# The last pair of an attention stage: an earlier load for the next stage, another order on ScalarE, and a check moved between two masks

**Trace summary.** One profiled execution on the slowest core, in us unless ns is written; L12 is line 12 of the kernel. 1 busy time (PEld: TensorE's weight loads), 2 busy tenths in 40 slices (PEclk: granted clock), 3 DMA queues, 4 the chain that ended last, 5 costly groups with the idle time before them and its releaser, 6 DMA issues.

```text
span 812.9 us, 16288 instructions
## 1 busy us (share of the span) xinstructions
PE 775.4 (95%) x5378; PEld 722.7 (89%) x5378; DVE 688.3 (85%) x1249; ACT 593.1 (73%) x1210; POOL 313.5 (39%) x378
## 2 busy tenths in 40 slices
PE   5998998789889999999999999999999999999998
PEld 4877777679879999999999999999999999999988
DVE  4998998589999888988889888988898888988854
ACT  4776776478878776887678767886778677867743
POOL 5999999222223222332233322332333232323211
PEclk8999999899999999999999999999999999999999
DMA  8899999410000010001000100010001000000000
GB/s 181 202 229 233 227 237 231 108 46 0 30 2 1 11 40 1 10 11 40 0 10 10 39 10 0 10 39 10 0 10 39 10 0 10 10 10 1 10 21 30
DMA packets 113686, 42.96 MB, mean 53 GB/s; under 512 B 102128, under 2 KB 111472, under 8 KB 113648
## 3 DMA queue, kind: packets, MB, share of 16 engines
q1 hardware_dynamic: 110848, 33.04, 17.0%
q0 software_dynamic: 2800, 9.45, 4.0%
HBM read 33.04 MB, written 9.44 MB: 52 GB/s over the span
## 4 chain that ended last, share of the span: by engine, by line
PE 65%; DVE 11%; SPq 9%; ACT 7%; issue 5%; DMA 2%; POOL 0%; ACTq 0%; DVEq 0%; POOLq 0%
PE h_ps L1040 18%; PE acc_ps L1066 17%; PE y_ps L1022 12%; PE z_ps L1084 12%; SPq L218 6%; SPq L232 2%; DVE work L1284 2%; PE z_ps L1094 2%; DVE rec L1276 2%; DVE den L1272 2%; ACT rec L1173 1%; ACT g_hi L1163 1%; DVE den L1289 1%; ACT rec L1175 1%; DMA work<-in_alpha_dram 1%
## 5 line engine op out<-in xcount | busy, mean ns | idle before, releaser
L1223 POOL TENSOR_TENSOR g_lo<-work,g_hi 128x384 fp32r<-128x384 f32 x128 | 130.8, 1022 | 401.4 <-ACT g_hi L1163 401.4
L1040 PE MATMUL h_ps<-x,w 128*128 (+1 forms) x1143 | 224.7, 340 | 5.9 <-DVE work L1294 4.3
L1066 PE MATMUL acc_ps<-g_hi,w 128*128 128x384 f32 x768 | 218.4, 338 | 2.3 <-POOL g_lo L1223 2.3
L1040 PEld LDWEIGHTS h_ps<-x,w 128*128 128x128 f32 x1143 | 200.4, 188 | 12.3 <-DVE work L1294 8.4
L1066 PEld LDWEIGHTS acc_ps<-g_hi,w 128*128 128x128 f32 x768 | 141.2, 188 | 2.8 <-POOL g_lo L1223 2.8
L1135 ACT ACTIVATE h<-h_ps 128x384 f32<-128x384 f32 x128 | 61.7, 482 | 98.8 <-PE h_ps L1040 98.7
L1066 PE MATMUL acc_ps<-g_lo,w 128*128 128x384 f32 x384 | 129.6, 338 | 0.0
L1289 DVE SCALAR_TENSOR_TENSOR den<-h,ncoef,den 128x384 f32<-128x384 f32 x128 | 78.6, 614 | 39.8 <-ACT den L1138 38.9
L1084 PE MATMUL z_ps<-w,x 128*128 128x512 f32 x396 | 99.9, 397 | 2.4 <-DVE lnT L1306 2.4
L1022 PE MATMUL y_ps<-w,lnT 128*128 128x384 f32 x528 | 99.9, 338 | 0.0
L1163 ACT ACTIVATE g_hi<-work 128x384 fp32r<-128x384 f32 x128 | 68.1, 532 | 38.3 <-DVE work L1284 35.1
(11 more groups left out here) (139 smaller groups left out, 1132.9 us busy)
## 6 DMA issues: line engine op xcount, KB each, us to landing
work<-in_alpha_dram SPq DMA_DIRECT2D x32, 144.0 KB, 3.7
chunks_qin<-in_q_dram SPq DMA_DIRECT2D x32, 144.0 KB, 3.2
chunks_kin<-in_k_dram SPq DMA_DIRECT2D x32, 144.0 KB, 3.8
chunks_vin<-in_v_dram SPq DMA_DIRECT2D x16, 288.0 KB, 4.2
wstage<-in_moe_w_in_dram POOLq DMA_DIRECT2D x9, 512.0 KB, 4.8
attention_out<-solu SPq DMA_DIRECT2D x64, 72.0 KB, 2.3
out_dram<-ysb SPq DMA_DIRECT2D x24, 192.0 KB, 1.8
x<-attention_out SPq DMA_DIRECT2D x7, 576.0 KB, 3.9
```

What stands on the lines that cost most here:

```text
L1040: mm = nc.tensor.matmul(h_ps[:, s % 2, 0:TT], w1[:, wz, kc, s * P:(s + 1) * P], xs[:, xz, kc, :], start=(n == 0), stop=(n == 3 * KC - 1))
L1066: mm = nc.tensor.matmul(acc_ps[:, dc, 0:TT], w2[:, wz, f, dc * P:(dc + 1) * P], rhs, start=(f == 0 and n == 0), stop=(f == FC1 - 1 and n = ...
L1223: nc.gpsimd.tensor_tensor(g_lo[:, 1 - o, :], gate[:, 1 - o, :], g_hi[:, 1 - o, :].bitcast(F32), ALU.subtract).then_inc(glo_done, 1)
```

**Starting point.**

- median of 3 runs: 814.25 us (813.9 to 814.34)
- the profiled execution, its own time: 814.97 us
- span from its first to its last instruction: 812.9 us
- TensorE busy share of the span: 95%
- VectorE, ScalarE, GpSimd: 85%, 73%, 39%
- attention stage, to the end of the copy of y(15): about 165 us of the span

**Computes.**

```python
for t in range(S):                      # q, k, v, alpha: (4, 8, 768, 48)
    state = alpha[:, :, t, :, None] * state + np.einsum('bhd,bhe->bhde', k[:, :, t], v[:, :, t])
    y[:, :, t] = np.einsum('bhd,bhde->bhe', q[:, :, t], state)
x = y as 3072 tokens of 384
h = x @ w_in                            # 384 -> 2048
g = (a0 + a1 h + a2 h^2 + a3 h^3) / (1 + |b0||h| + |b1| h^2 + 1e-6)
x = g @ w_out                           # 2048 -> 384
...                                     # a second such layer with h * softmax(h), a norm, and w_out2
```

**Change tried.** SP issues the load of x0 in body 15, between the store of y(13) and the load of v(15). The waits for the k and alpha side stay (a_turned, range_seen); the wait for the stores now counts those up to y(12) and stands ahead of the store of y(13). ACT makes the high parts of x0 at the end of body 15, ahead of its copy of y(14); in body 16 it starts with the squares of v(15). DVE makes the check of bounds in body 16 between its two masks, and the verdict right after the second mask. PE makes the counting matmul ahead of the chunk products of k and v, into the tile turn_k in place of ring.

```diff
@@ sync body @@
-            if i_is(n, NPAIR):
-                wait_alone(sp, a_turned, NPAIR * 2, carrier)
-                wait_alone(sp, range_seen, NPAIR, carrier)
-                wait_alone(sp, att_stored, (NPAIR - 2) * 64, carrier)
-                first_tokens(sp, scratch, over)
...
+            if i_is(n, NPAIR - 1):
+                wait_alone(sp, att_stored, (NPAIR - 3) * 64, carrier)
             if not isinstance(n, int) or n >= 2:
                 wait_alone(sp, y_copied, n - 1, carrier)
                 store(n - 2)
+            if i_is(n, NPAIR - 1):
+                wait_alone(sp, a_turned, NPAIR * 2, carrier)
+                wait_alone(sp, range_seen, NPAIR, carrier)
+                first_tokens(sp, scratch, over)
@@ tensor body @@
                 pe.wait_ge(ktok_ready, n)
+                if i_is(n, NPAIR):
+                    pe.wait_ge(tally, 6)
+                    nc.tensor.matmul(turn_k[0:1, 0, 0:1], okay[:, 4:5], ones[:], start=True, stop=True).then_inc(counted, 1)
                 pe.wait_ge(v_loaded[p], (i + o) * 16)
                 wait(pe, y_copied, m)
...
-                if i_is(n, NPAIR):
-                    pe.wait_ge(tally, 6)
-                    nc.tensor.matmul(ring[0:1, 0, 0:1], okay[:, 4:5], ones[:], start=True, stop=True).then_inc(counted, 1)
@@ scalar body: squares_of_v(n, p, loads) has the two waits and the one activation that stood at L431 to L437 @@
             if i_is(n, NPAIR):
-                act.wait_ge(x0_loaded, 16)
-                act.wait_ge(k_turned, NPAIR)
-                act.wait_ge(ksq_seen, NPAIR)
-                for kc in range(over.x.shape[3]):
-                    nc.scalar.activation(over.x[:, 0, HI, kc, :], ..., ACT.Copy).then_inc(over.xhi_done, 1)
+                squares_of_v(n, p, i + o)
...
-            if stage2(n):
-                (squares of v, as before)
+            if stage2(n) and stage1(n):
+                squares_of_v(n, p, i + o)
+            if i_is(n, NPAIR - 1):
+                act.wait_ge(x0_loaded, 16)
+                act.wait_ge(q_turned, NPAIR)
+                act.wait_ge(ksq_seen, NPAIR)
+                for kc in range(over.x.shape[3]):
+                    nc.scalar.activation(over.x[:, 0, HI, kc, :], ..., ACT.Copy).then_inc(over.xhi_done, 1)
             if stage2(n):
                 act.wait_ge(y_done, n)
@@ vector body @@
                 mask(0, 4)
+            if i_is(n, NPAIR):
+                tally_bounds()
...
                 mask(4, NC)
-
+            if i_is(n, NPAIR):
+                judge()
+            if stage2(n):
                 dve.wait_ge(m_done, n)
@@ tally_bounds() is what stood at L514 to L524 behind the bodies, judge() what stood at L525 and L526, reading turn_k @@
```

More of the change, by code:

```diff
@@ L386, in scalar, with squares_of_v @@
     def scalar(act):
+        def squares_of_v(n, p, loads):
+            act.wait_ge(v_loaded[p], loads * 16)
+            if stage1(n):
+                act.wait_ge(ksq_seen, n + 1)
+            else:
+                act.wait_ge(vsq_seen, n - 1)
+            nc.scalar.activation(junk[:, 0:2 * NC * D], vin[:, p].rearrange("p j c d -> p (j c d)"), ACT.Square,
+                                 accum_out=seen[:, 4, bass.ds(n - 1, 1)]).then_inc(vsq_seen, 1)
         def body(n, o, i):
@@ L390, in body @@
             if i_is(n, NPAIR):
-                act.wait_ge(x0_loaded, 16)
-                act.wait_ge(k_turned, NPAIR)
-                act.wait_ge(ksq_seen, NPAIR)
-                for kc in range(over.x.shape[3]):
-                    nc.scalar.activation(over.x[:, 0, HI, kc, :], x0_of(over.work, *over.x.shape[3:])[:, kc, :],
-                                         ACT.Copy).then_inc(over.xhi_done, 1)
+                squares_of_v(n, p, i + o)
             if stage1(n):
@@ L429, in body @@
                                      accum_out=seen[:, 3, bass.ds(n, 1)]).then_inc(ksq_seen, 1)
-            if stage2(n):
[L431 to L437, removed]
+            if stage2(n) and stage1(n):
[5 more added lines that the diff above has]
+                for kc in range(over.x.shape[3]):
+                    nc.scalar.activation(over.x[:, 0, HI, kc, :], x0_of(over.work, *over.x.shape[3:])[:, kc, :],
+                                         ACT.Copy).then_inc(over.xhi_done, 1)
             if stage2(n):
@@ L502, in body, with tally_bounds, judge @@
                                         ALU.mult).then_inc(kp_ready, 1)
+        def tally_bounds():
+            dve.wait_ge(range_seen, NPAIR)
+            dve.wait_ge(qsq_seen, NPAIR)
+            dve.wait_ge(ksq_seen, NPAIR)
+            dve.wait_ge(vsq_seen, NPAIR)
+            nc.vector.tensor_reduce(ext[:], seen[:], AX.X, ALU.max).then_inc(tally, 1)
+            dve.wait_ge(tally, 1)
+            nc.vector.tensor_scalar(okay[:, 0:1], ext[:, 0:1], RECIPROCALS_MAX, None, ALU.is_le).then_inc(tally, 1)
+            for x, top in ((1, HIGH_MAX), (2, SQUARES_MAX), (3, SQUARES_MAX), (4, SQUARES_MAX)):
+                dve.wait_ge(tally, 1 + x)
+                nc.vector.scalar_tensor_tensor(out=okay[:, x:x + 1], in0=ext[:, x:x + 1], scalar=top, in1=okay[:, x - 1:x],
+                                               op0=ALU.is_le, op1=ALU.mult).then_inc(tally, 1)
+        def judge():
+            dve.wait_ge(counted, 1)
+            nc.vector.tensor_scalar(fits[:], turn_k[0:1, 0, 0:1], P - 0.5, None, ALU.is_ge).then_inc(over.judged, 1)
         def mask(first, end):
@@ L512, in vector @@
         iterations(dve, body)
[L514 to L526, removed]
     return Programs(sync, gpsimd, tensor, scalar, vector)
```

**Outcome.** New time over old: 0.9963, so close to no change.

| | before | changed |
|---|---|---|
| median | 814.4 us (14 runs, 811.22 to 817.17) | 811.07 us (14 runs, 808.4 to 815.23) |
| ratio, 95% interval | | 0.9963 (0.9945 to 0.9982) |
| profiled execution, its own time | 814.97 us | 809.14 us |
| span | 812.9 us | 807.1 us |

The two profiled executions differ by 5.8 us, more than the medians do. With 14 runs a side the times of one kernel spread over 6 to 7 us; the first three of before, within 0.44 us, had not shown that.

The account below looks back on a forecast made before the run. The last body was taken as bound by the load of x0; 2.61 + 2.45 + 0.35 - 0.20 = 5.2 us off gave 809.8 from the profiled execution, 809.05 from the median, so 809.4 us, range 808.4 to 812.0.

Parts of the forecast that it names:

- the base of 814.25: Median of the kernel before; taking the forecast gain of 5.2 us from it gives 809.05 us.
- Part 1: Body 15: x0 issued 1.35 us sooner and landing in 3.9 us, so first_h starts 2.61 us earlier.
- Part 2: Last body, TensorE: idle of 2.76 us shrinks to some 0.16, the clock is kept; gain 2.45 us.
- rival 1: TensorE's clock falls all the same from some idle left; gain only 2.6 us, 811.65; chance 0.18.
- Part 3: Body 16: counting matmul ahead of chunk products loses 0.2 us, L324 right behind L316 gains 0.35 us.
- Part 4: ScalarE's new order behind the wait for x0: copy of y(14), squares of v(15), ktok; all hidden, squares by 0.3 us.
- The forecast floor: Earliest start of first_h on TensorE: the end of the transposes of k, at 152.54 us.
- Rivals 2, 3 and 5: In order: x0 lands no faster, 5.16 us (0.10); v(15) becomes late (0.06); ScalarE held before copy of y(14), slower (0.03).
- Rival 4: Timed executions already land x0 in 3.9 us and the clock never falls; 812.75, not told from none; chance 0.08.

Follow-up runs that it names:

- the filled one: Kernel before plus twelve matmuls of 384 columns on weights ahead of first_h, filling TensorE's idle; 816.47 us beside 816.66, ratio 1.0002.
- the split behind the copy: Changed kernel, but ScalarE makes the high parts of x0 behind its copy of y(14); 812.29 us beside 813.99 of before, ratio 0.9974.
- x0 ahead of the store: Changed kernel with the load of x0 ahead of the store of y(13) in place of behind it; 811.08 us beside 813.99 of before, ratio 0.9978.
- changed again: The changed kernel without any edit, for a second profile and timing; 814.63 us beside 816.66 of before, ratio 0.9973.
- load alone: Kernel before with only the load of x0 and its split moved to body 15; 814.65 us beside 816.66, ratio 0.9983.
- v first: Changed kernel with the load of v(15) ahead of that of x0, both in body 15; 814.3 us beside 814.53 of before, ratio 0.9994.
- ktok first: Changed kernel with ktok ahead of the squares of v(15) on ScalarE in body 16; 814.95 us beside 814.53 of before, ratio 0.9993.
- check alone: Changed kernel with the load of x0 and its split back in body 16; 816.57 us beside 816.66 of before, ratio 1.0004.

**Why the prediction was right, and where its sizes were off.**

The direction, the mechanism and the range held: 811.07 us lies between 808.4 and 812.0. The gain was put at 4.85 us from the median and measured as 3.3; over the three timings of the changed kernel the medians lie 3.3, 2.0 and 4.5 us under those of before. With the ratio of its second timing, 0.9973, the base of 814.25 would have given 812.05, just outside, so that the range held was in part luck. The parts agree with the times: the means of the table are 3.69 + 8.07 = 11.76 us for before and 2.12 + 6.05 = 8.16 for the changed kernel, a difference of 3.6 us. They are means of four and of three profiles, and as close an agreement as this is luck too.

*Part 1, the load, forecast 2.61.* Near in the profiled pair (4.70 to 2.40, that is 2.30) and too large by the four and three profiles: 3.69 to 2.12, 1.57 us. The sum had two terms. The earlier issue, 1.35 us, was right: x0 is issued 3.4 to 3.5 us behind the first issue of the store of y(13) in the six profiles with the late load, and 1.9 to 2.0 us behind it in the three of the changed kernel. The new wait ahead of that store, put at nothing, cost nothing that shows: SP paused 0.19 us before the store, 0.13 us in the kernel before. The term that was mis-sized is the shorter time to landing, put at 5.16 - 3.9 = 1.26; the means are 4.63 and 4.04, 0.6 us. I took the 5.16 us as due to v ahead of x0, and 3.9 as that of a load with nothing ahead. But with v ahead x0 landed in 3.9 us in two profiles, and with v behind it took 3.9 to 5.0. The order on the queue is not shown to matter.

How much of both terms counts depends on when kp ends, which I had read from one profile. The load part is the time to landing, plus 2.29 us, less the time from the issue of x0 to the end of kp, and never under the floor of 1.71, where TensorE goes from the transposes straight into `first_h`. In the first profile that is 5.16 + 2.29 - (150.61 - 147.86) = 4.70, and it comes out within 0.02 us in every profile but two: the filled one, and the split behind the copy, where ScalarE was not free when x0 landed. From the first issue of the store of y(13) to the end of kp it took 5.8 to 6.1 us in five profiles (before, its second, changed, its third, x0 ahead of the store), 7.0 to 7.3 in six, and 8.3 in three (changed again, load alone, v first). Those three are the ones in which the granted clock was at half somewhere between 141 and 147 us. Where kp came early, the load part fell from 4.70 and 4.83 to 2.40 and 2.24, nearly the forecast; where it came later there was less to win. How often each case comes is not known.

*Part 2, the clock, forecast 2.45.* A part of its own, and real. At the full clock the old chain part is 6.26 to 6.35 us (idle filled, load alone), with a fall 7.75 to 7.85 in three executions, 1.5 us more, and 8.86, 2.6 more, in the first profile, where it was at half from 154.20 to 161.00. So the size was that of the longest fall seen. The fear that the fall comes by chance whatever the order (rival 1, and the page of the Trainium skill beside it) did not come true in this stretch: none in eight profiles with the early load. In the late order it came four times in six, behind idles of 0.5 to 2.9 us, and once not, behind 0.76; the sixth had its idle filled. That is an association, and what makes the clock fall was not shown. What the Trainium skill says there (TensorE: Matmul & The Clock Gate, "What's actually happening", that the monitor's windows run free of the kernel) fits that the length of the idle does not decide it alone; no run tells whether that is the cause. The prediction was wrong that its trace has one fall to show. It had another, near the start of the attention stage, in the windows of the kernel before (columns as in the earlier trace rows):

```profile
16.00:18.00 2.00, 2.00 (x15) 1.78 (x14) 1.72 (x3) 0.00 (x0) 2.00 (x1) 0.50 1.00 194
```

*Part 3, the check, forecast 0.35 - 0.20 = 0.15.* Measured 0.21 to 0.30, a little more than forecast; the counting matmul started before the attention products had ended (154.57, with 153.92 + 0.72 = 154.64), so less than its 0.19 us lay on the path. The measured value is a difference between single profiles. The tally was through at 154.27, 0.3 us ahead of it (forecast: 0.4), and the run with ktok first shows what happens when this cover is gone.

*Part 4, ScalarE's order and SP's.* Hidden, as forecast: copy of y(14), squares and ktok ended at 151.95, some 152.6 and 153.24 in the changed profile, and the final copy waited for L325, not for the store of y(14). The forecast floor, the end of the transposes, was the right one. Rivals 2, 3 and 5 did not come in it: x0 landed in 4.06 us, v(15) landed 4.6 us behind its issue, at 151.0, before the squares began at 151.85, and ScalarE was not held so long that the store of y(14) bound the final copy.

*Rival 4* (the timed executions lack what the trace shows) had a chance of 0.08, and half of it held: a landing of over 5 us came in two of the four profiles of before, not in all. The other half did not: the clock fell in every profile of before. I had argued against it with a median only 0.72 us below the profiled time. That argument is void: kp ended anywhere from 148.9 to 156.7 us over the profiles, and this scatter of the stage upstream, nearly 8 us, covers any such difference. (The "some 3.6 us" there should have been 1.26 + 2.45 = 3.7.) Why it scatters was not tried. The profiles do show this: in the eight with a fall of the clock somewhere between 56 and 147 us kp ended at 152.0 to 156.7, in the six others at 148.9 to 152.3. Whether the falls made the stage late, or what made it late also made the clock fall, is open.

**What to carry to other kernels.**

Measure a change in one stage between two instructions of that stage, not by the whole time: here the whole time scattered by 6 to 7 us with nothing changed, the chain part by 0.01 in the three profiles of the changed kernel. In the four of before it scattered by 1.1, since there the clock fell, so one profile was not enough for that either. And before sizing a gain from one stall in one profile, look at what else in the trace has the same transfer; the longest case is the one that catches the eye. When work is put between two steps of an idle engine, follow its inputs too: the check was free only because the squares that it reads were moved ahead of a copy that waits.

**What was not expected of the hardware.**

The clock of TensorE fell in all four profiles of before although the idle before `first_h` was only 0.5 us in one (with 0.97 us before the attention products ahead of it), and not with 0.76 us (and 0.96) in the check alone. It fell in other places too, in some executions of every order: in the second profile of before the windows (columns as in the earlier trace rows) show it in the stage behind:

```profile
232.00:236.00 4.00, 4.00 (x14) 3.37 (x13) 3.34 (x7) 2.06 (x4) 1.02 (x1) 0.60 0.03 8
```

From the start of the final copy to the end that execution took 811.9 - 161.53 = 650.4 us, where the first profile and the changed kernel's took 648.7 and 648.9. All fourteen profiles fall into these two groups: 650.3 or 650.4 us in the eight whose clock fell between 228 and 240 us, 648.7 to 648.9 in the six where it did not. So a fall there costs some 1.6 us, and whether an execution has one is part of the scatter that hides a change of this size.
